# Retention: the loads of q, k and v issued by GpSimd, the weights and constants by SyncE

## The diff under test

GpSimd issues the loads of q, k and v, from its own program, where it also scales k. It issues q0, k0, k1 and v0 before the loads of phi and tau, then k2, the second pair of q and v1, and only then scales k0. In the loop it issues a v before it waits for its turn to scale, and a k, and in every second turn a pair of q, right after it. SyncE keeps the constants and the weights, with the same wait for `y_ready` in each turn. The buffers and their number stay. A loop variable `v` over two tiles is renamed to `w`, with no effect.

```diff
--- before.py
+++ after.py
@@ -286,24 +286,6 @@
                 sp.dma_start(W[:, slot * SLOT:(slot + 1) * SLOT].rearrange("p (k d) -> p k d", k=KF),
                              src[e].rearrange("(k p) d -> p k d", p=P)).then_inc(w_in[slot], 16)
 
-            def load_k(n):
-                sp.wait_ge(ks_ready, n + 1)
-                sp.dma_start(k_raw[n % 3].rearrange("p (h d) -> p h d", h=H),
-                             k[n // CH, :, n % CH * P:(n % CH + 1) * P, :].rearrange("h p d -> p h d")).then_inc(k_in[n % 3], 16)
-
-            def load_v(n):
-                sp.wait_ge(y_ready, n + 1)
-                sp.dma_start(v_raw[n % 3].rearrange("p (h d) -> p h d", h=H),
-                             v[n // CH, :, n % CH * P:(n % CH + 1) * P, :].rearrange("h p d -> p h d")).then_inc(v_in[n % 3], 16)
-
-            def load_two_q(m):
-
-                if m >= 2:
-                    sp.wait_ge(qs_ready, 2 * m - 2)
-                b, at = m // (CH // 2), m % (CH // 2) * 2 * P
-                sp.dma_start(q_raw2[m % 2].rearrange("p (h x) -> p h x", h=H),
-                             q[b, :, at:at + 2 * P, :].rearrange("h (p o) d -> p h (o d)", o=2)).then_inc(q_in[m % 2], 16)
-
             def quarter_w1(e, slot, at):
                 sp.dma_start(W[:, slot * SLOT + at * F:slot * SLOT + (at + 1) * F], w1[e, at * P:(at + 1) * P, :]
                              ).then_inc(w_in[slot], 16)
@@ -316,17 +298,9 @@
             def first_quarter(m):
                 quarter_w1(m // QUARTERS, m // QUARTERS, m % QUARTERS)
 
-            load_two_q(0)
-            load_k(0)
             sp.dma_start(cst[:, EARLY:CONSTS], consts[:, EARLY:CONSTS]).then_inc(all_consts_in, 16)
             for n in range(NT):
-                if n + 1 < NT:
-                    load_k(n + 1)
-                if n == 0:
-                    load_two_q(1)
-                elif n % 2 and n + 3 < NT:
-                    load_two_q((n + 3) // 2)
-                load_v(n)
+                sp.wait_ge(y_ready, n + 1)
                 for m in range(max(n - 2, 0) * 3 // 2, max(n - 1, 0) * 3 // 2):
                     if m < FIRST * QUARTERS:
                         first_quarter(m)
@@ -645,6 +619,30 @@
         def _(pool):
             pool.sem_inc(ks_ready, 3)
 
+            def load_k(n):
+                pool.wait_ge(ks_ready, n + 1)
+                pool.dma_start(k_raw[n % 3].rearrange("p (h d) -> p h d", h=H),
+                               k[n // CH, :, n % CH * P:(n % CH + 1) * P, :].rearrange("h p d -> p h d")
+                               ).then_inc(k_in[n % 3], 16)
+
+            def load_v(n):
+                pool.wait_ge(y_ready, n + 1)
+                pool.dma_start(v_raw[n % 3].rearrange("p (h d) -> p h d", h=H),
+                               v[n // CH, :, n % CH * P:(n % CH + 1) * P, :].rearrange("h p d -> p h d")
+                               ).then_inc(v_in[n % 3], 16)
+
+            def load_two_q(m):
+
+                if m >= 2:
+                    pool.wait_ge(qs_ready, 2 * m - 2)
+                b, at = m // (CH // 2), m % (CH // 2) * 2 * P
+                pool.dma_start(q_raw2[m % 2].rearrange("p (h x) -> p h x", h=H),
+                             q[b, :, at:at + 2 * P, :].rearrange("h (p o) d -> p h (o d)", o=2)).then_inc(q_in[m % 2], 16)
+
+            load_two_q(0)
+            load_k(0)
+            load_k(1)
+            load_v(0)
             phi_blocks = phi.rearrange("(jj r p) s -> r p jj s", r=4, p=D)
             for side, blocks in ((0, (0, 3)), (1, (1, 2))):
                 for o in range(2):
@@ -661,14 +659,23 @@
                                         k_raw[n % 3].rearrange("p (h d) -> p h d", h=H), fac, ALU.mult
                                         ).then_inc(ks_ready, 1)
 
-            scale_k(0)
-            scale_k(1)
+            load_k(2)
+            load_two_q(1)
+            load_v(1)
+            for n in range(2):
+                scale_k(n)
+                load_k(n + 3)
             for n in range(NT - 2):
                 c = n % CH
+                load_v(n + 2)
                 if c < CH - 1:
                     pool.wait_ge(update_ready, n - n // CH + 1)
                 pool.wait_ge(scores_ready, n + 1)
                 scale_k(n + 2)
+                if n + 5 < NT:
+                    load_k(n + 5)
+                if n % 2 and n + 3 < NT:
+                    load_two_q((n + 3) // 2)
 
             pool.wait_ge(row_parts, 2)
             nc.gpsimd.tensor_copy(rows4[:, :, 2:4, :], rows4[:, :, 0:2, :].bitcast(fp32)).then_inc(rows_built, 1)
@@ -733,8 +740,8 @@
             pool.wait_ge(gate_ready, 1)
             pool.dma_start(token_gates.rearrange("(p n) o -> p (n o)", p=P), gate[:, :]).then_inc(gate_out, 16)
             pool.wait_ge(gate_out, 16)
-            for v in range(WT):
-                load_gates(0, v)
+            for w in range(WT):
+                load_gates(0, w)
             for i in range(2, 4):
                 pool.wait_ge(sT_ready, i)
                 load_rows(i)
```

## What the kernel has to compute

```python
for t in range(S):                                   # S = 768
    state = gamma[None, :, None, None] * state + np.einsum('bhd,bhe->bhde', k[:, :, t], v[:, :, t])
    y[:, :, t] = scale * np.einsum('bhd,bhde->bhe', q[:, :, t], state)
# x: (3072, 512), the heads beside each other
logits = x @ phi                                     # (3072, 32)
slot_input = softmax_over_tokens(logits).T @ x       # 8 experts x 4 slots
for e in range(E):
    slot_out[e] = relu(slot_input[e] @ w1[e]) @ w2[e]      # 512 -> 1024 -> 512
x = softmax_over_slots(logits) @ slot_out
# second mixture: each token to its best expert, cosine router
for e in range(E):
    out[mask_e] = gate_w[mask_e, None] * (relu(x[mask_e] @ w1b[e]) @ w2b[e])
```

## Baseline

| | |
|---|---|
| time, median of 3 runs | 368.03 us (367.32 to 368.49) |
| span of the profiled execution | 366.7 us |
| busy: PE, PEld, DVE, ACT, POOL | 334.3, 250.6, 140.7, 136.4, 105.7 us |
| queue q1, hardware_dynamic | 77808 packets, 57.27 MB |
| queue q0, software_dynamic | 4096 packets, 9.53 MB |
| q: 12 loads on SyncE's queue, 512 KB each | 6.2 us from issue to landing |
| k: 24 loads on SyncE's queue, 256 KB each | 5.7 us |
| v: 24 loads on SyncE's queue, 256 KB each | 7.0 us |
| w1 in quarters and the like: 36 loads, 512 KB each | 6.7 us |

### One profiled run, no edit

How to read it: one execution, slowest core, us unless ns; L and a number is a source line. 1 busy time by engine, 2 the same in 40 slices (tenths; PEclk the granted TensorE clock), 3 DMA queues, 4 the chain that set the end, 5 groups by cost and what they waited for, 6 DMA issues and landing times.

```text
span 366.7 us, 8946 instructions
## 1 busy us (share of the span) xinstructions
PE 334.3 (91%) x3536; PEld 250.6 (68%) x3537; DVE 140.7 (38%) x257; ACT 136.4 (37%) x243; POOL 105.7 (29%) x111
## 2 busy tenths in 40 slices
PE   7699999999999997999853999999999999999990
PEld 4588778787877874333141377888888888888870
DVE  2475565554455534604039982220222022201200
ACT  6255445455444533012011655442344224432310
POOL 4221121122112210001120365543644364533221
PEclk9899999999999999899965899999999999999996
DMA  8999999999999999899667501211211121111010
GB/s 210 243 289 263 286 293 297 297 273 257 279 289 287 269 342 377 289 389 386 226 174 266 206 22 57 72 59 45 72 44 57 43 72 43 57 46 59 30 63 31
DMA packets 81966, 67.46 MB, mean 184 GB/s; under 512 B 52648, under 2 KB 65144, under 8 KB 81920
## 3 DMA queue, kind: packets, MB, share of 16 engines
q1 hardware_dynamic: 77808, 57.27, 53.3%
q0 software_dynamic: 4096, 9.53, 7.8%
q10 hardware_dynamic: 16, 0.02, 0.0%
HBM read 58.93 MB, written 7.88 MB: 182 GB/s over the span
## 4 chain that ended last, share of the span: by engine, by line
PE 69%; DMA 10%; DVE 7%; SPq 7%; POOL 2%; issue 2%; ACT 0%; POOLq 0%; DVEq 0%
PE ps L1457 33%; PE psAB L1215 5%; PE psAB L1241 5%; PE psAB L1304 4%; DMA W<-in_k_dram 4%; DMA W<-in_moe_w_dram 3%; PE psAB L1448 3%; PE ps L1233 3%; PE ps L1147 3%; PE psAB L1248 2%; PE ps L1159 2%; SPq L308 2%; DMA W<-in_q_dram 2%; PE ps L1172 2%; SPq L352 2%
## 5 line engine op out<-in xcount | busy, mean ns | idle before, releaser
L1035 DVE SCALAR_TENSOR_TENSOR h_low<-psAB,h_high 128x1024 fp32r<-128x1024 f32 x24 | 28.3, 1220 | 98.5 <-ACT h_high L571 98.5
L660 POOL TENSOR_TENSOR W<-W,cst 128x512 f32<-128x512 f32 x24 | 25.7, 1071 | 100.2 <-DMA W<-in_k_dram 65.7
L583 ACT ACTIVATE yout<-ps,gates 128x512 f32<-128x512 f32 x24 | 16.5, 689 | 88.1 <-PE ps L1457 86.8
L1457 PE MATMUL ps<-w_high,h_high 128*128 x176 | 44.7, 396 | 0.0
L1457 PE MATMUL ps<-w_low,h_high 128*128 x176 | 43.6, 390 | 0.0
L1457 PE MATMUL ps<-w_high,h_low 128*128 x176 | 43.5, 389 | 0.0
L694 POOL DMA_INDIRECT out_dram<-yout,target x24 | 24.2, 1010 | 62.5 <-ACT yout L583 61.8
L815 DVE TENSOR_TENSOR W<-psAB,cst 128x1024 f32<-128x1024 f32 x24 | 29.4, 1224 | 25.5 <-PE psAB L1215 25.5
L1457 PEld LDWEIGHTS ps<-w_low,h_high 128*128 128x128 f32 x176 | 33.0, 188 | 7.1
L1457 PEld LDWEIGHTS ps<-w_high,h_low 128*128 128x128 f32 x176 | 33.0, 188 | 6.9
L1457 PEld LDWEIGHTS ps<-w_high,h_high 128*128 128x128 f32 x176 | 32.2, 188 | 6.6 <-issue 0.3
(11 more groups left out here) (238 smaller groups left out, 457.6 us busy)
## 6 DMA issues: line engine op xcount, KB each, us to landing
W<-in_moe_w_dram SPq DMA_DIRECT2D x36, 512.0 KB, 6.7
W<-in_moe_w_dram SPq DMA_DIRECT2D x7, 2048.0 KB, 10.4
W<-in_q_dram SPq DMA_DIRECT2D x12, 512.0 KB, 6.2
W<-in_k_dram SPq DMA_DIRECT2D x24, 256.0 KB, 5.7
W<-in_v_dram SPq DMA_DIRECT2D x24, 256.0 KB, 7.0
W<-in_moe_w_dram SPq DMA_DIRECT2D x2, 1024.0 KB, 6.1
w_raw<-in_moe_w_dram SPq DMA_DIRECT2D x4, 512.0 KB, 9.1
token_rows<-rows POOLq DMA_DIRECT2D x4, 384.0 KB, 4.7
```

The source lines that it names most:

```text
L660: nc.gpsimd.tensor_tensor(ks[n % 2].rearrange("p (h d) -> p h d", h=H), k_raw[n % 3].rearrange("p (h d) -> p h d", h=H), fac, ALU.mult).th ...
L1035: V.scalar_tensor_tensor(h_low[u][:, part_of], psAB[:, part_of], 0.0, h_high[u][:, part_of].bitcast(fp32), ALU.max, ALU.subtract).then_inc ...
L1457: return mm(z, of_tile(h, v)[:, j, :], w[:, ds(at + j * DM, DM)], **flags)
```

## Forecast, written ahead of the run

The prediction took TensorE to bound the retention stage. A later start of +3.5 us and -1.5 us from late loads gone sum to +2.0 us, giving 370.0 us, range 366.3 to 376.5 (chances: faster 0.18, same 0.17, slower 0.65).

## Measured

New time over old: 1.237, so slower.

The kernel after takes 455.95 us (453.95 to 457.6, 4 runs), the kernel before on the same chip 368.26 us: a ratio of 1.237, 95% interval 1.231 to 1.242. That is 87.7 us more, where 370.0 us was forecast and 376.5 us was the upper end of the range. The profiled execution of after has a span of 451.9 us. Ratios with an interval are taken from fast executions alone (within 1.5% of the fastest of their kernel), so one can differ slightly from the quotient of two medians.

What follows compares the result with a forecast made beforehand.

Steps and rivals of the forecast that it cites:

- What TensorE bounds stays bounded by TensorE: Retention stage: TensorE sets the pace, so the stage gives back nothing of the second chunk's 3.5 us delay.
- The late start: Start of the kernel: GpSimd's serial issues delay first scores some 3.9 us and the second chunk about 3.5 us.
- strongest way to the fast side: Quicker issues, q landing in 5 us: start costs 1.5 us, TensorE's 3 us input waits go; 366.5 us; no chance given.
- Late loads of k go, a gain of 1.5 us: Retention stage: with weights alone on SyncE, late-k surplus goes; about 1.2 us in 78-111 us, 1.5 us in the sum.
- The rival named on the slow side: GpSimd's 1024-piece issues cost well over 1 us, or land slowly beside weights: 375 us and more; no chance given.

## Afterwards

### Why the prediction was wrong: the place of q's issue

The main cause of the 87.7 us is that each pair of q is issued when it is already needed. In the kernel before, SyncE issued a pair 9.8 us ahead of its use in the step looked at (issue at 74.2 us, use at 84.0), and a pair landed in 6.2 us (median). In the kernel after, GpSimd issues it behind its scaling of the k of the chunk before the pair's: issue at 84.67, wanted from about 84.7, landed at 90.9. This happens at each of the ten pairs after the first two, and TensorE stands still for 4.6 to 7.6 us each time (a pair lands in 6.9 us, median). With q issued one pair earlier, still by GpSimd, and all else as in the kernel after, the time was 373.1 us instead of 456.0; with q held back to the late moment in the kernel before, and all issues on SyncE, it was 432.9 instead of 368.9. So issuing q late costs 83 us on GpSimd and 64 on SyncE; that GpSimd issues the loads costs 4 us with q in time and 23 with q late. The place decides, and the issuer adds to it.

**"What TensorE bounds stays bounded by TensorE".** The prediction took the retention stage as paced by TensorE (busy 94 to 98% of the time in its rows) and took it that it would stay so, so that the loads could only cost at the start. This is the step that failed. TensorE was the bound only as long as every load was issued ahead of its use. The prediction priced each issue (0.9 us), counted them and never compared, for the loop, the moment of issue with the moment of use. A late load of q in the loop thus stood in its sum at nothing; measured, it was 82 of the 87.7 us. The diff shows it: `load_two_q((n + 3) // 2)` stood in SyncE's turn n, which by its waits ran up to three chunks ahead of TensorE. In GpSimd's turn n it stands behind the wait for the state update of chunk n. The same index in another engine's loop is another point in time. k and v kept a lead (in GpSimd's turn n the k of chunk n + 5 is issued, three turns before it is scaled, and the v of chunk n + 2), and no wait for them of any size appears.

**The size of a late load.** The loss goes beyond the open landing. TensorE stood still for 64.4 us in the ten waits for scaled q, and its transposes took 1.11 or 1.12 us behind each of them instead of 0.66; in the wait looked at the granted clock behind it was 0.50, 1.2 GHz. With unused products in the waits it stayed at 2.4 GHz (granted clock 1.00 between 55 and 95 us) and the kernel took 435.5 us, 20.4 less. Together these are 84.8 us, against 82.2 lost in the 23 chunks behind the first; the parts overlap a little. The start adds 4.3.

**The late start: right.** The forecast had the second chunk 3.5 us back, from GpSimd's issues one after another and the second pair of q at 14 to 17 us. It was used at 15.94, the first scores came 4.3 us later and the second 3.3 us (20.34 against 17.06). In the kernel with q a pair earlier this start is all that is left of the loss: 4.1 us of time. A part of it was not foreseen: the very first pair of q, issued at nearly the same time (1.39 against 1.21 us), was used at 8.92 us instead of 5.61. The start of 1.5 us that the prediction named as its strongest way to the fast side, with q landing in 5 us, did not come: the second pair was used 7.0 us after its issue.

**Late loads of k go, a gain of 1.5 us: the waits went, the gain is not shown.** With q issued a pair earlier GpSimd waits for no k between 13 and 142 us (60.8 us before), and TensorE's idle time between 78 and 111 us falls from 1.83 to 0.66 us, as forecast. But the time from the second scores to the last, 118.6 us before, is 117.5 in that kernel, 119.8 with the first loads back on SyncE as well and 118.8 with k0 also scaled earlier: one execution of each, and no gain that holds.

**The rival named on the slow side** was that issues on GpSimd take well over 1 us or that transfers land slowly beside the weights, at 375 us and more. The issues took 0.92 us. The landing beside the weights is 6.9 us, and 5.5 with the weights moved behind the retention stage, which made the last chunk 18 us earlier. This multiplies the cause but is not it: 68 us of the delay stay. The Trainium skill, "DMA: Bandwidth & Descriptors", section "Issuing engines are not separate DMA queues", says that transfers of all issuing engines share the same 16 transfer engines, and that a second issuer saves sequencer time alone. The runs agree: with everything else put right, moving 56 of the 60 loads from SyncE to GpSimd gave a ratio of 1.003 (0.999 to 1.007), no difference clear of the noise.

What stays open: why q issued late by SyncE lands in 5.4 us and issued late by GpSimd in 6.9. Also, with q alone put back on SyncE the kernel took 375.4 us (ratio 1.014, 1.006 to 1.022), with one stall of 2.5 us that no row explains. With q issued ahead of k in a turn instead of behind it the time fell by 13.8 us, where ten issues of 0.92 us account for 9.

### What to carry to other kernels

When a load moves to another engine's program, compare for each stream the moment of issue with the moment of first use, in the loop and not only at the start, and ask whether the lead still exceeds the landing time in the profile (in the steps looked at 9.8 against 6.2 us before, about 0 against 6.9 after). A loop index says nothing of time: an engine that runs ahead of the others may issue for turn n + 3 safely, while one that works in step with them must issue a turn or two earlier for the same lead. Here a load that was late once in every second turn cost its landing and, on TensorE, the slow clock behind each wait, about a quarter of the total; mending the index gave back 83 us, more than anything else that was tried.

### What the runs showed that was not expected

- Unused products in an unavoidable wait paid: 6 products of 128x512 before each of 10 late transposes took the kernel from 456.0 to 435.5 us, since TensorE was then granted 1.00 and not 0.76 of its clock (mean over 55 to 95 us).
- The profile counts far fewer packets for the loads that GpSimd issues: 25134 in all after, 81966 before, with the same 67.46 MB. The time to land is much the same: k 5.4 us against 5.7, q 6.9 against 6.2, v 6.5 against 7.0, although the transfer engines of the retention stage were half idle in the kernel after.
- With q issued in time by GpSimd the transfer engines of the retention stage are nearly as full as before (share 1.00, 299 GB/s between 55 and 95 us), and TensorE is busy for 39.58 of these 40 us all the same.
- 3.7 us won at the start of the retention stage of the kernel before, by issuing its second pair of q earlier and its late constants later, were given back within the stage, where GpSimd's waits for k grew from 65.7 to 88.3 us: 368.4 us against 367.6.
